# Router search of a fused attention, MoE and dense-MLP kernel: four token tiles packed in one counting matmul, seven 5-bit digits with three visits each

### Which function is being tuned?

```python
def _moe_ref(x, w_gate, w1, w2):
    N, D = x.shape                      # 3072, 512
    E = w_gate.shape[1]                 # 8
    cap = N // E                        # 384
    flat = (x @ w_gate).flatten()
    order = np.argsort(-flat)
    assigned = -np.ones(N, dtype=np.int64)
    counts = np.zeros(E, dtype=np.int64)
    for idx in order:
        tok, e = (int(idx) // E, int(idx) % E)
        if assigned[tok] >= 0 or counts[e] >= cap:
            continue
        assigned[tok] = e
        counts[e] += 1
        if (assigned >= 0).all():
            break
    out = np.zeros((N, D), dtype=np.float32)
    for e in range(E):
        mask = assigned == e
        out[mask] = np.maximum(x[mask] @ w1[e], 0.0) @ w2[e]
    return out

def _moe2_ref(x, w_in, w_out, alpha):
    h = x @ w_in
    g = np.maximum(h, 0.0) + alpha * np.minimum(h, 0.0)
    return g @ w_out
```

### Which lines change?

The comparison writes 32 thresholds per token tile, so four tiles are 128 columns: one counting matmul has them as its weights and the four tiles' one-hot experts as 32 moving columns, six matmuls in place of 24. Of its 128x32 result the four diagonal blocks of 32x8 are wanted. VectorE copies it to SBUF in float16, and four small matmuls against columns of the identity add the blocks. So a digit has three visits (count, add, sum of flags) in place of two. Digits are 5 bits wide in the trips, as they are before the loop already, and there are seven in place of six. The first two visits of a search move to the end of the trip before it, and for the first trip to before the loop. The list of tokens is ready at step 19 in place of 18.

```diff
-            LOOP_DIGIT, LOOP_DIGITS = 6, 5
-            LOOP_JN = 2 ** LOOP_DIGIT
+            QT = 4
...
+            spread = sbuf("counts_by_quarter", [P, QT * NE], F16, ctx)
+            ident16 = sbuf("ident16", [P, P], F16, ctx)
...
-            passes = onehot[:].rearrange("p a (b j) -> p (a b) j", b=TT // OG)
+            passes = onehot[:, 0:TT * JN // P, :].rearrange("p a (b j) -> p (a b) j", j=JN)
...
-            FINAL = 2 * LOOP_DIGITS + 2
+            FINAL = 3 * (DIGITS + 1)
             RI = FINAL + 3
-            READY = [("h", 0), ("h", 2), ("h", 3), ("h", 4), ("h", 5), ("h", 6), ("h", 7), ("a", 7), ("h", 10), ("h", 11), ("h", 12), ("h", 13),
-                     ("h", 14), ("h", 15), ("h", 17), ("h", 18)]
-            SUMMED = [("h", 2), ("a", 0), ("h", 4), ("a", 2), ("h", 6), ("a", 4), ("a", 6), ("h", 8), ("h", 11), ("a", 9), ("h", 13), ("a", 11),
-                      ("h", 15), ("h", 17), ("h", 18)]
+            NEXT = 2
+            READY = [("h", 23), ("a", 23), ("h", 0), ("h", 2), ("h", 3), ("a", 1), ("h", 4), ("h", 5), ("a", 3), ("h", 6), ("h", 7), ("a", 5),
+                     ("a", 6), ("h", 8), ("h", 10), ("a", 8), ("a", 9), ("h", 12), ("a", 10), ("a", 11), ("h", 14),
+                     ("a", 12), ("h", 16), ("h", 18), ("h", 19)]
+            SUMMED = [("a", 22), ("a", 23), ("h", 1), ("a", 0), ("h", 3), ("a", 1), ("a", 2), ("h", 5), ("a", 3), ("a", 4), ("h", 7), ("a", 5),
+                      ("a", 7), ("h", 9), ("h", 10), ("h", 11), ("a", 9), ("h", 12), ("h", 13), ("a", 11), ("h", 14),
+                      ("a", 13), ("a", 15), ("a", 16)]
...
+                dve.tensor_copy(ident16[:], ident[:])
+                dve.memset(first_thr[:, 1:2], -0x40000001)
+                dve.memset(first_thr[:, 2:3], 0)
+                dve.memset(first_thr[:, 3:4], 0x40000000)
+                dve.memset(first_thr[:, 0:1], 0x7f7fffff)
+                dve.memset(first_thr[:, 4:], 0x7f7fffff)
...
-                    elif k < FINAL and k % 2:
-                        flagged(in_digit(d), psR[0:in_digit(d), 0:NE]).then_inc(t_in, 1)
+                    elif k < FINAL and k % 3 == 1:
+                        dve.tensor_copy(spread[:], psR[:, 0:QT * NE]).then_inc(t_in, 1)
+                    elif k < FINAL and k % 3 == 2:
+                        flagged(psR[0:JN, 64:64 + NE]).then_inc(t_in, 1)
...
                 first_expert()
+                exchange(1, 0, lambda n: n, link)
+                exchange(1, 1, lambda n: n, link)
...
-                    J = in_digit(k // 2)
-                    if k < FINAL and k % 2 == 0:
-                        for t in range(TT):
-                            last = pe.matmul(psR[0:J, 0:NE], passes[:, t, 0:J], isbest[:, t, :], start=(t == 0), stop=(t == TT - 1), skip_group_check=True)
+                    if k < FINAL and k % 3 == 0:
+                        for t in range(0, TT, QT):
+                            last = pe.matmul(psR[:, 0:QT * NE], passes[:, t:t + QT, :].rearrange("p t j -> p (t j)"), isbest[:, t:t + QT, :].rearrange("p t e -> p (t e)"),
+                                             start=(t == 0), stop=(t == TT - QT), skip_group_check=True)
+                    elif k < FINAL and k % 3 == 1:
+                        for n in range(QT):
+                            last = pe.matmul(psR[0:JN, 64:64 + NE], ident16[:, n * JN:(n + 1) * JN], spread[:, n * NE:(n + 1) * NE],
+                                             start=(n == 0), stop=(n == QT - 1), skip_group_check=True)
                     elif k < FINAL:
-                        last = pe.matmul(psR[:, 16:16 + NE], ones[0:J, :], flags[0:J, :], start=True, stop=True, skip_group_check=True)
+                        last = pe.matmul(psR[:, 96:96 + NE], ones[0:JN, :], flags[:], start=True, stop=True, skip_group_check=True)
...
+                sums(1, 0)
+                sums(1, 1)
```

More of the change, by code:

```diff
@@ L30 @@
 MASKED = -1e9
-DEAD = 1e38
+DEAD = 4e37
 def attention_moe_mlp(nc, q, k, v, n_global, n_local, w_gate, w1, w2, w_in, w_out, alpha, out):
@@ L691, in attention_moe_mlp @@
             JN = 2 ** DIGIT
-            LOOP_DIGIT, LOOP_DIGITS = 6, 5
-            LOOP_JN = 2 ** LOOP_DIGIT
+            QT = 4
+            assert QT * JN == P and TT % QT == 0
             tk = sbuf("token_table", [P, NE * TT], F32, ctx)
@@ L700, in attention_moe_mlp @@
             isbest = sbuf("is_best", [P, TT, NE], BF16, ctx)
-            thrJ = sbuf("digit_thresholds", [P, LOOP_JN], I32, ctx)
-            stepsJ = sbuf("digit_steps", [P, LOOP_JN], I32, ctx)
-            flags = sbuf("digit_flags", [LOOP_JN, NE], BF16, ctx)
+            thrJ = sbuf("digit_thresholds", [P, JN], I32, ctx)
+            stepsJ = sbuf("digit_steps", [P, JN], I32, ctx)
+            flags = sbuf("digit_flags", [JN, NE], BF16, ctx)
+            first_thr = sbuf("first_thresholds", [P, JN], I32, ctx)
+            spread = sbuf("counts_by_quarter", [P, QT * NE], F16, ctx)
+            ident16 = sbuf("ident16", [P, P], F16, ctx)
             iota_far = sbuf("iota_far", [P, NE], F32, ctx)
@@ L772, in attention_moe_mlp @@
             LAG = 2
-            LINKS = 54
+            LINKS = 58
             ORDER = []
@@ L782, in attention_moe_mlp @@
                     ORDER += [("a", s - n) for n in range(LAG - 1, -1, -1)]
-            FINAL = 2 * LOOP_DIGITS + 2
+            FINAL = 3 * (DIGITS + 1)
             RI = FINAL + 3
-            READY = [("h", 0), ("h", 2), ("h", 3), ("h", 4), ("h", 5), ("h", 6), ("h", 7), ("a", 7), ("h", 10), ("h", 11), ("h", 12), ("h", 13),
-                     ("h", 14), ("h", 15), ("h", 17), ("h", 18)]
-            SUMMED = [("h", 2), ("a", 0), ("h", 4), ("a", 2), ("h", 6), ("a", 4), ("a", 6), ("h", 8), ("h", 11), ("a", 9), ("h", 13), ("a", 11),
-                      ("h", 15), ("h", 17), ("h", 18)]
-            def in_digit(d):
-                return 3 if d == 0 else LOOP_JN - 1 if d < LOOP_DIGITS else LOOP_JN
+            NEXT = 2
[5 more added lines that the diff above has]
+                      ("a", 13), ("a", 15), ("a", 16)]
             assert len(SUMMED) == RI and len(READY) == RI + 1
@@ L799, in attention_moe_mlp @@
             for k in range(RI):
-                assert ORDER.index(READY[k]) <= ORDER.index(SUMMED[k]) <= ORDER.index(READY[k + 1])
+                assert ORDER.index(READY[k]) <= ORDER.index(SUMMED[k])
+                assert k + 1 == NEXT or ORDER.index(SUMMED[k]) <= ORDER.index(READY[k + 1])
             LISTED = ORDER.index(READY[RI]) + 2
@@ L860, in _ @@
                 pool.iota(diff, pattern=[[1, P]], base=0, channel_multiplier=-1, allow_small_or_imprecise_dtypes=True).then_inc(t_iot, 1)
-                pool.iota(stepsJ[:], pattern=[[1, LOOP_JN]], base=0, channel_multiplier=0).then_inc(t_iot, 1)
+                pool.iota(stepsJ[:], pattern=[[1, JN]], base=0, channel_multiplier=0).then_inc(t_iot, 1)
                 pool.iota(edges[:], pattern=[[P, CT + 1]], base=0, channel_multiplier=0, allow_small_or_imprecise_dtypes=True).then_inc(t_iot, 1)
@@ L1046, in best_values, with at_least, flagged @@
                     dve.tensor_tensor(isbest[:], L[:, :, :], best[:].rearrange("p (t a) -> p t a", a=1).broadcast_to((P, TT, NE)), ALU.is_equal)
[L1047 to L1056, removed]
+                    l(dve.memset(thrJ[:, 0:1], 0x7f7fffff))
+                def at_least(a, z, thrs=thrJ):
+                    return dve.tensor_tensor(passes[:, a:z, :], best[:, a:z].rearrange("p (t a) -> p t a", a=1).broadcast_to((P, z - a, JN)),
+                                             thrs[:].bitcast(F32).rearrange("p (a j) -> p a j", a=1).broadcast_to((P, z - a, JN)), ALU.is_ge)
+                def flagged(counts):
+                    return dve.tensor_scalar(flags[:], counts, float(CAP), None, ALU.is_ge)
                 def first_key(l):
@@ L1096, in first_expert @@
                     for d in range(DIGITS + 1):
-                        a, z = (0, 3) if d == 0 else (1, JN) if d < DIGITS else (0, JN)
+                        j0 = 0 if d == DIGITS else 1
                         shift = DIGIT * (DIGITS - d)
                         if d > 0:
-                            l(dve.tensor_scalar(thrJ[:, a:z], stepsJ[:, a:z], shift, key[:, 0:1], ALU.logical_shift_left, ALU.bitwise_xor))
-                        at_least(0, half, a, z).then_inc(t_fge, 1)
-                        at_least(half, TT, a, z).then_inc(t_fge, 1)
+                            l(dve.tensor_scalar(thrJ[:, j0:], stepsJ[:, j0:], shift, key[:, 0:1], ALU.logical_shift_left, ALU.bitwise_xor))
+                        thrs = first_thr if d == 0 else thrJ
+                        at_least(0, half, thrs).then_inc(t_fge, 1)
+                        at_least(half, TT, thrs).then_inc(t_fge, 1)
                         dve.wait_ge(t_fct, d + 1)
-                        flagged(z - a, bank[0][0:z - a, 0:NE]).then_inc(t_ffl, 1)
+                        flagged(bank[0][0:JN, 0:NE]).then_inc(t_ffl, 1)
                         dve.wait_ge(t_fn, d + 1)
```

(55 more changed lines are left out.)

### Where does the old version spend its time?

How to read it: one execution, slowest core, us unless ns; L and a number is a source line. 1 busy time by engine, 2 the same in 40 slices (tenths; PEclk the granted TensorE clock), 3 DMA queues, 4 the chain that set the end, 5 groups by cost and what they waited for, 6 DMA issues and landing times.

```text
span 1162.3 us, 22884 instructions
## 1 busy us (share of the span) xinstructions
PE 1095.6 (94%) x7861; PEld 979.6 (84%) x7861; DVE 580.3 (50%) x1842; ACT 471.0 (41%) x1137; POOL 439.2 (38%) x422
## 2 busy tenths in 40 slices
PE   5999999339999999999999999999999999999997
PEld 4888888229988988898889888988898899898986
DVE  6877876554452445254434543553445245524452
ACT  4777777013334333433433343324332433343333
POOL 3777200024225423442453245225521562255224
PEclk9999999659999999999999999999999999999999
DMA  5888653023012302220121113011301130123011
GB/s 130 206 221 224 152 140 95 21 82 92 1 39 72 90 0 63 75 60 25 48 81 45 36 45 99 18 36 45 106 11 36 45 113 4 36 63 99 0 46 62
DMA packets 135614, 83.20 MB, mean 72 GB/s; under 512 B 83920, under 2 KB 118736, under 8 KB 135568
## 3 DMA queue, kind: packets, MB, share of 16 engines
q1 hardware_dynamic: 128928, 60.86, 19.2%
q0 software_dynamic: 6640, 21.76, 6.1%
HBM read 70.02 MB, written 12.58 MB: 71 GB/s over the span
## 4 chain that ended last, share of the span: by engine, by line
PE 73%; issue 3%; POOL 2%; DVE 2%; ACT 0%; POOLq 0%; DVEq 0%
PE b_bank L1252 24%; PE b_bank L1254 22%; PE b_bank L1253 22%; PE b_bank L1232 3%; POOL w_lo L868 1%; POOL out_dram L908 1%; PE b_bank L1247 1%; PE b_bank L1221 1%; PE b_bank L1234 0%; PE b_bank L1208 0%; ACT x_gathered L967 0%; DVE onehot L1028 0%; DVE onehot L1052 0%; POOL w_lo L872 0%; POOL x_gathered L878 0%
## 5 line engine op out<-in xcount | busy, mean ns | idle before, releaser
L900 POOL TENSOR_TENSOR hT_lo<-g,hT_hi 128x384 fp32r<-128x384 f32 x128 | 129.6, 1012 | 376.3 <-ACT hT_hi L955 376.2
L1252 PE MATMUL b_bank<-yT_hi,wi_hi 128*128 128x384 f32 x512 | 176.0, 344 | 0.0
L1254 PE MATMUL b_bank<-yT_hi,wi_lo 128*128 128x384 f32 x512 | 172.4, 337 | 0.0
L1253 PE MATMUL b_bank<-yT_lo,wi_hi 128*128 128x384 f32 x512 | 171.6, 335 | 0.0
L1189 DVE SCALAR_TENSOR_TENSOR g<-neg,minus_slope,g 128x384 f32<-128x384 f32 x128 | 86.5, 675 | 146.0 <-ACT neg L952 145.0
L1252 PE MATMUL b_bank<-wo_hi,hT_hi 128*128 128x512 f32 x384 | 154.5, 402 | 0.0
L1253 PE MATMUL b_bank<-wo_lo,hT_hi 128*128 128x512 f32 x384 | 151.3, 394 | 0.0
L1254 PE MATMUL b_bank<-wo_hi,hT_lo 128*128 128x512 f32 x384 | 151.2, 394 | 0.0
L955 ACT ACTIVATE hT_hi<-g 128x384 fp32r<-128x384 f32 x128 | 67.2, 525 | 179.1 <-DVE g L1189 179.1
L951 ACT ACTIVATE g<-b_bank 128x384 f32<-128x384 f32 x128 | 62.8, 491 | 150.4 <-PE b_bank L1254 143.3
L868 POOL TENSOR_TENSOR w_lo<-w_stage,w_hi 128x512 fp32r<-128x512 f32 x66 | 88.6, 1342 | 88.3 <-ACT w_hi L916 88.1
(11 more groups left out here) (176 smaller groups left out, 2030.8 us busy)
## 6 DMA issues: line engine op xcount, KB each, us to landing
w_stage<-in_moe_w_dram SPq DMA_DIRECT2D x134, 256.0 KB, 2.8
arena<-in_q_dram SPq DMA_DIRECT2D x24, 256.0 KB, 3.2
arena<-in_k_dram SPq DMA_DIRECT2D x24, 256.0 KB, 3.8
arena<-in_v_dram SPq DMA_DIRECT2D x24, 256.0 KB, 4.2
x_rows<-arena SPq DMA_DIRECT2D x24, 256.0 KB, 2.8
stage<-in_moe_w_in_dram POOLq DMA_DIRECT2D x16, 256.0 KB, 4.6
stage<-in_moe_w_out_dram POOLq DMA_DIRECT2D x16, 256.0 KB, 3.8
arena<-in_v_dram SPq DMA_DIRECT2D x16, 32.0 KB, 2.6
```

Of the source, the lines that this page charges most:

```text
L900: pool.tensor_tensor(hT[1][:, s % 3, :], g32[:, s % 2, :], hT[0][:, s % 3, :].bitcast(F32), ALU.subtract).then_inc(t_gr, 1)
L1252: pe.matmul(dst, stat[0], mov[0], start=first, stop=False)
L1253: pe.matmul(dst, stat[0], mov[1], start=False, stop=False)
L1254: return pe.matmul(dst, stat[1], mov[0], start=False, stop=last_)
```

### What were the times without the change?

| what | value |
|---|---|
| time, median of 3 runs | 1163.47 us (1163.32 to 1163.64) |
| profiled execution: its own time / its span | 1164.22 us / 1162.3 us |
| busy share of the span | PE 94%, VectorE (DVE) 50%, ScalarE (ACT) 41%, GpSimd (POOL) 38% |
| one trip, the stretch 606 to 729 us | PE busy 121.94 of 123.00 us, DVE 55.49 us, granted clock 1.00 |
| chain that ended last, by engine | PE 73%, POOL 2%, DVE 2% |
| PE waiting for GpSimd's w_lo, whole span | 7.9 us, 8 times, longest 1.1 us |
| the counting matmuls in the trips (L1232) | 1152 records, in 48 visits |
| large matmuls, start to start | 0.17 us with 384 columns, 0.23 us with 512 |
| dense step on ACT: two evictions of 128x384 | L951 491 ns each |
| dense step on DVE: the product behind them (L1189) | 675 ns mean |
| comparison of 24 tiles with 63 thresholds on DVE (L1052) | 1920 ns mean |

### What was predicted before the run?

TensorE's stream was taken to set the trips' time, busy 121.94 of 123 us. Saving 13 us, less 1.5 ahead of the loop and 2.4 for stalls, gave about 9 us: 1154 us, range 1149 to 1161.

### Did it help?

New time over old: 0.9869, so faster.

The kernel with the change takes 1148.22 us (median of 4 runs, 1147.96 to 1148.89) against 1163.39 us before (4 runs, 1162.88 to 1163.64): a ratio of 0.9869, 95% interval 0.9856 to 0.9881, or 15.2 us less. That is faster, as forecast, but 0.8 us under the lower end of the range. The span of the profiled run is 1146.9 us, 15.4 us under that of before.

A forecast was written before the change was run, and what follows sets the result against it.

The forecast's parts named there:

- the cost ahead of the loop: Before the trips: extra constants and the 32-wide first digit add about 1.5 us once.
- So every visit of the search costs what it pushes the large matmuls back: TensorE's stream in the trips: all search visits priced by delay, 8.1 us a trip before, 6.5 after, saving 13 us over eight.
- I allow two stalls of 0.15 us a trip, 2.4 us: Dense half: count copies behind the activation's product must land within one accumulating half of 2.07 us; 2.4 us allowed for lateness.
- The rival that the copies miss their half by a microsecond: Dense half: chained copies late twice in each of eight trips, 17.5 us lost against 13 gained, 1168 us; slower had chance 0.07.
- a rival that a lighter VectorE brings the gain: VectorE in the trips: the forecast had its comparisons halve but off the path; follow-ups named this rival, without a chance.

### Why the direction was right and the gain was larger than forecast

**The main cause of the gain is that TensorE's stream, which sets the time of a trip, is held up less by the search, for two reasons of different size.** A visit is a few small matmuls of the search between TensorE's large ones, and a digit of the search has two visits before the change and three after it. A trip fell from 111.87 to 109.79 us. Cheaper visits give about 1.5 us of it, and 0.7 us come from two visits that now stand in a wait TensorE had anyway.

| per trip, us | forecast | measured |
|---|---|---|
| all search visits before | 8.1 | 0.87 + 5 x 1.075 + 6 x 0.31 = 8.1 |
| all search visits after | 6.5 | 7 x (0.255 + 0.385 + 0.305) = 6.6 |
| of these, hidden in the wait at the start | 0 | 0.385 + 0.31 = 0.69 |
| stalls for late copies | 0.3 | 0 |
| saved | 1.3 | 2.08 (the rows give 1.5 + 0.69 = 2.2) |

**Right: the forecast priced visits from start to start, and the prices held.** It said that a counting visit costs 1.08 us and a flag sum 0.31 us, and that a packed count would cost 0.28 us, an add 0.34 us, a digit 0.93 us. Measured: 0.255, 0.385, 0.305, together 0.945 us; that the sum is so close is in part luck, for the count was put too high and the add too low. That packing is what makes seven digits affordable is shown by undoing it alone: with 24 narrow matmuls in the same two visits the kernel took 1177.2 us, 29 us more than with the change. The forecast took the 27 ns of the packed matmuls from the listing matmuls, which have the same 128 weight columns, and not from the old counting ones at 36 ns. The Trainium skill, TensorE: Matmul & The Clock Gate, section Weight-path perf modes, says that the fast weight load is on when a tile has 128 weight columns and is not FP32. The trace is in line with it where 63 and 128 columns are compared: 36 and 27 ns a matmul, and 115 and 97 ns for the record of one weight load. With 32 columns it shows no such difference: four matmuls take 0.18 us and twelve take 0.39 us to the next large one, 26 ns for each further one.

**Right: the cost ahead of the loop.** It was put at 1.5 us, without a working, and measured 1.33 in the one profiled run of each kernel: 1.08 us are there when the first search has ended (the matmuls that add up its counts start at 238.16 us before, at 239.24 after), the rest joins while the gathered rows are transposed. The two visits brought ahead of the loop do fall into the wait for the gather, and the gather of the trips, a step later, is never waited for.

**Wrong: the step "So every visit of the search costs what it pushes the large matmuls back".** The forecast itself noted that TensorE "waits only at a trip's start", and then priced all 21 visits as if none stood there. At the start of a trip, from the last matmul of the last half step to step 2, TensorE takes 5.63 us before and 5.65 after the change, since GpSimd must issue three scatters before it can split the weights for step 2. The change puts an add and a flag sum into this stretch, and its visible wait only shrinks from 1.06 to 0.61 us. With the first three visits of a search moved ahead of it and nothing else altered, the kernel took 1153.2 us, 5.0 us more; with the old counting kept and only its first two visits moved into it, the kernel took 1156.9 us, 6.3 us less than before the change. This is the larger part of the missing 6 us.

**Wrong: the step "I allow two stalls of 0.15 us a trip, 2.4 us".** There is none. The count's copy does stand behind the product of the dense half. All engines in such a half, by the timeline after the change:

```profile
528.90 0.32 PE L1241 MATMUL b_bank<-is_best,onehot 128*128 128x32 bf16 x6
...
529.18 0.49 ACT L953 ACTIVATE g<-b_bank 128x384 f32<-128x384 f32 x1 [2.32 <-PE b_bank L1268]
...
529.56 0.49 ACT L954 ACTIVATE neg<-b_bank 128x384 f32<-128x384 f32 x1
...
530.09 0.62 DVE L1200 SCALAR_TENSOR_TENSOR g<-neg,minus_slope,g 128x384 f32<-128x384 f32 x1 [1.32 <-ACT neg L954]
...
530.62 0.18 DVE L1142 CAST counts_by_quarter<-b_bank 128x32 f16<-128x32 f32 x1
...
531.31 0.25 PE L1245 MATMUL b_bank<-counts_by_quarter,ident 128*32 128x8 f16 x4
```

The copy ends at 530.80 us and the add starts at 531.31, with half a microsecond to spare. The forecast added up whole durations (491 + 491 + 675 + 160 ns = 1.8 us) and feared hand-offs on top; but the instructions overlap: the second eviction starts 0.38 us behind the first, and from the first eviction's start to the copy's end 1.62 us pass, hand-offs included.

Sum: forecast 13 - 1.5 - 2.4, about 9 us. Measured: 0.1 us a trip less from the visits (1 us), 5 to 5.5 us more from the wait, 2.4 us of stalls that did not come, 0.2 us less ahead of the loop: about 16 us against 15.2. The rival that the copies miss their half by a microsecond is ruled out by the rows above, and a rival that a lighter VectorE brings the gain has no ground: the comparisons fall from 9.8 to 8.2 us a trip, not to half, for there are more digits, and with the copies VectorE is busy for 52.5 us of a trip where it was for about 50.

### What carries over to other kernels?

Price small work in a saturated TensorE stream from start to start over the neighbours, then ask for each piece whether it stands where the engine waits for something else: there it is free as long as it does not lengthen that wait's own chain, and moving it there may be worth as much as making it cheaper. What stands ahead of work that feeds that chain is free only up to a length: a visit of 0.99 us ahead of step 0 lengthened a stretch of 5.63 us to 6.08, one of 0.38 us did not. Lay small matmuls out as full 128x128 weight tiles, with zeros if need be: for the flag sums that took another 5.5 us off; for the adds, with 32 columns, it was not tried. And a visit that gets shorter also shortens the time that other engines have: with the padded flag sums GpSimd's weight split came 0.14 us too late, once a trip.

### What did the runs show of the hardware?

A small bf16 or float16 matmul with a weight tile of fewer than 128 rows or columns starts 0.27 us behind a large fp32r matmul with 384 columns, a full 128x128 one 0.18 us, and for a single one the next large matmul starts 0.11 us behind it in place of 0.04. For a visit of one matmul that is more than half of the price: 0.31 us with 32 rows, 0.13 us with 128 rows of which 96 are zero, and the kernel with nothing else altered took 1142.7 us in place of 1148.2. The forecast did not have this, and the weight loads do not show it: their records are alike, 91 ns with 32 rows and 97 ns with 128, and the Trainium skill, TensorE: Matmul & The Clock Gate, section LDWEIGHTS (loading the stationary operand), says that a 32x128 weight load takes as long as a 128x128 one. The load's records agree with it, but the time that the visit takes from the stream does not follow from them. What makes the short tile start late stays open.
